# Loading the second output weight last and splitting it in eight pieces between the first squares

## The edit

The load of the second output weight moves from behind the eighth V block to the end of the loads of the head. Its split moves from the head to the first chunk: eight pieces of 256 columns, one behind every second of the first 16 squares. The wait of TensorE ahead of the first product with that weight counts one split of the second input weight and eight pieces.

```diff
+PIECE = 256
...
                 if n == 5:
                     load_q(1, 1)
-                if n == 7:
-                    sp.wait_ge(w_out1_split, 1)
-                    sp.dma_start(w_stage[0][:], w_out2).then_inc(w_out2_loaded, 16)
             sp.dma_start(v_last_sb[:], v_last).then_inc(v_loaded[KV_BLOCKS], 16)
...
             sp.dma_start(w_in1_sb[:, 0:split], w_in1[:, 0:split]).then_inc(w_in1_first_loaded, 16)
             sp.dma_start(w_in1_sb[:, split:D_FF], w_in1[:, split:D_FF]).then_inc(w_in1_loaded, 16)
+            sp.wait_ge(w_out1_split, 1)
+            sp.dma_start(w_stage[0][:], w_out2).then_inc(w_out2_loaded, 16)
...
-                        pe.wait_ge(w2_split, 2)
+                        pe.wait_ge(w2_split, 1 + D_FF // PIECE)
...
             split_probs(0)
-            pool.wait_ge(w_out2_loaded, 16)
-            split_weight(w_out2_hi[:], w_out2_lo[:], w_stage[0][:], 3, w2_split)
             round_probs(1)
...
+            def split_w_out2(piece):
+                if piece == 0:
+                    pool.wait_ge(w_out2_loaded, 16)
+                columns = slice(piece * PIECE, (piece + 1) * PIECE)
+                split_weight(w_out2_hi[:, columns], w_out2_lo[:, columns], w_stage[0][:, columns], 3 + piece, w2_split)
...
                     if there and sharing(n):
                         square_first(n)
+                    if first(i) and j % 2 == 1:
+                        split_w_out2(j // 2)
```

## The program it belongs to

```python
agent_v = softmax(scale * agents @ k.T) @ v          # 49 x 128
x = softmax(scale * q @ agents.T) @ agent_v          # 12480 x 128
h = x @ moe_w_in                                     # 12480 x 2048
g = where(h >= 1, h, where(h <= -1, 0, (h + 1)**2 / 4))
x = g @ moe_w_out                                    # 12480 x 128
g = s * maximum(x @ moe2_w_in, 0)**2 + b             # 12480 x 2048
out = g @ moe2_w_out                                 # 12480 x 128
```

## Where the time went without the edit

| | before |
|---|---|
| median of 3 runs | 1066.2 us |
| the profiled execution | 1066.97 us |
| its span | 1064.8 us |
| TensorE (PE) busy | 1045.0 us, 98% |
| VectorE (DVE) busy | 896.5 us, 84% |
| ScalarE (ACT) busy | 899.6 us, 84% |
| GpSimd (POOL) busy | 835.1 us, 78% |
| DMA moved | 36.12 MB |
| granted TensorE clock | 0.995 of full speed |

### Profiler output for the unedited kernel

How to read it: one execution, slowest core, us unless ns; L and a number is a source line. 1 busy time by engine, 2 the same in 40 slices (tenths; PEclk the granted TensorE clock), 3 DMA queues, 4 the chain that set the end, 5 groups by cost and what they waited for, 6 DMA issues and landing times.

```text
span 1064.8 us, 25622 instructions
## 1 busy us (share of the span) xinstructions
PE 1045.0 (98%) x9354; PEld 959.8 (90%) x9354; DVE 896.5 (84%) x1461; ACT 899.6 (84%) x1748; POOL 835.1 (78%) x1222
## 2 busy tenths in 40 slices
PE   8799999999999999999999999999999999999998
PEld 7667999999999999999998999999998999998886
DVE  4787888888888888888888888888888888888876
ACT  3377888888888888889889889889889888888887
POOL 1765888888888888888888888888888888888850
PEclk9999999999999999999999999999999999999999
DMA  9800000000000000000000000000000000000000
GB/s 351 320 18 18 2 28 28 2 28 28 1 29 28 4 26 28 6 24 28 9 21 28 9 21 28 8 21 28 10 20 28 9 21 28 10 10 19 2 11 19
DMA packets 14874, 36.12 MB, mean 34 GB/s; under 512 B 1936, under 2 KB 10912, under 8 KB 14368
## 3 DMA queue, kind: packets, MB, share of 16 engines
q1 hardware_dynamic: 14752, 34.50, 9.4%
HBM read 23.40 MB, written 6.39 MB: 28 GB/s over the span
## 4 chain that ended last, share of the span: by engine, by line
ACT 41%; DVE 29%; issue 16%; PE 10%; DMA 2%; POOL 1%; SPq 1%; ACTq 0%; DVEq 0%; POOLq 0%
DVE ps_h L1241 19%; ACT sb_g_hi L1019 18%; ACT sb_square L1011 15%; DVE sb_g_lo L1226 4%; ACT sb_square L1057 3%; DVE sb_y_lo L1269 2%; DVE sb_t_probs L1098 2%; PE ps_h L717 2%; ACT sb_relu L1048 2%; DVE sb_y L1264 2%; DMA sb_w_stage<-in_moe_w_out 1%; PE ps_o L762 1%; PE ps_job L737 1%; ACT sb_y_hi L1066 1%; DMA sb_kv_ring<-in_v 1%
## 5 line engine op out<-in xcount | busy, mean ns | idle before, releaser
L1372 POOL TENSOR_TENSOR sb_g_lo<-sb_square,sb_g_hi 128x500 fp32r<-128x500 f32 x376 | 478.8, 1273 | 31.4
L1241 DVE SCALAR_TENSOR_TENSOR ps_h<-sb_square,ps_h 128x500 f32<-128x500 f32 (+1 forms) x400 | 271.9, 680 | 93.4 <-ACT sb_square L1011 88.2
L1019 ACT ACTIVATE sb_g_hi<-ps_h 128x500 fp32r<-128x500 f32 (+1 forms) x400 | 235.8, 590 | 109.7 <-DVE ps_h L1241 109.6
L1226 DVE SCALAR_TENSOR_TENSOR sb_g_lo<-ps_h,sb_g_hi 128x500 fp32r<-128x500 f32 (+1 forms) x400 | 270.9, 677 | 39.2 <-ACT sb_g_hi L1019 14.8
L762 PE MATMUL ps_o<-sb_g_hi,sb_w_out_hi 64*128 64x500 f32 x746 | 290.5, 389 | 1.5 <-ACT sb_out_ring L1043 1.5
L717 PE MATMUL ps_h<-sb_y_hi,sb_w_in_hi 64*128 64x500 f32 x748 | 290.0, 388 | 0.1
L717 PE MATMUL ps_h<-sb_y_hi,sb_w_in_lo 64*128 64x500 f32 x748 | 287.7, 385 | 0.0
L717 PE MATMUL ps_h<-sb_y_lo,sb_w_in_hi 64*128 64x500 f32 x748 | 287.4, 384 | 0.0
L762 PE MATMUL ps_o<-sb_g_hi,sb_w_out_lo 64*128 64x500 f32 x746 | 287.2, 385 | 0.0
L762 PE MATMUL ps_o<-sb_g_lo,sb_w_out_hi 64*128 64x500 f32 x746 | 286.9, 385 | 0.0
L1231 DVE TENSOR_SCALAR sb_below<-ps_h 128x500 f32<-128x500 f32 (+1 forms) x376 | 252.1, 670 | 0.9 <-PE ps_h L693 0.7
(11 more groups left out here) (163 smaller groups left out, 2632.3 us busy)
## 6 DMA issues: line engine op xcount, KB each, us to landing
sb_q_ring<-in_q SPq DMA_DIRECT2D x25, 250.0 KB, 2.9
sb_kv_ring<-in_v SPq DMA_DIRECT2D x12, 512.0 KB, 14.4
out<-sb_out_ring SPq DMA_DIRECT2D x24, 250.0 KB, 2.1
sb_kv_ring<-in_k SPq DMA_DIRECT2D x11, 512.0 KB, 10.9
sb_probs_swap<-sb_probs_t SPq DMA_DIRECT2D x48, 95.7 KB
sb_w_stage<-in_moe_w_out SPq DMA_DIRECT2D x2, 1024.0 KB, 12.3
sb_w_stage<-in_moe_w_in SPq DMA_DIRECT2D x1, 1024.0 KB, 17.3
sb_w_in<-in_moe_w_in SPq DMA_DIRECT2D x1, 768.0 KB, 15.5
```

Of the source, the lines that this page charges most:

```text
L1019: nc.scalar.activation(g1_hi[:, place % SPLIT_RING, 0:width(n)], h1_bank(n, place), ACT.Relu).then_inc(g1_hi_ready, 1)
L1226: nc.vector.scalar_tensor_tensor(g1_lo[:, slot, 0:columns], h1_bank(n, place), 0.0, as_f32(g1_hi[:, slot, 0:columns]), ALU.max, ALU.subtra ...
L1241: nc.vector.scalar_tensor_tensor(h, square1[:, place % WORK_RING, 0:width(n)], 1.0, h, ALU.min, ALU.add).then_inc(g1_summed, 1)
L1372: nc.gpsimd.tensor_tensor(g2_lo[:, place % SPLIT_RING, 0:columns], square, as_f32(hi), ALU.subtract).then_inc(g2_split, 1)
```

## Timing with the edit

New time over old: 1.0018, so close to no change.

| | before | after |
|---|---|---|
| median of 18 runs each | 1067.56 us | 1070.12 us |
| the profiled execution | 1066.97 us | 1070.87 us |
| its span | 1064.8 us | 1068.8 us |
| granted TensorE clock | 0.995 | 0.992 |

The changed kernel is slightly slower: the ratio is 1.0018 with a 95% interval of 1.0009 to 1.0026, that is 1.9 us (1.0 to 2.8 us) of 1067.6 us; the medians themselves are 2.6 us apart. The change lies within the half per cent that was forecast, and on the slow side of it.

What follows compares the result with a forecast made beforehand. The prediction took the kernel, where the change acts, as bound first by loads, then by the chain of the first items. It summed 1066.2 - 1.7 (head) + 2.0 (POOL's pieces) = 1066.5 us, between 1063.5 and 1069.8.

Steps and rivals of the forecast that it cites:

- The verdict: Whole kernel: no measurable change; within 0.5% 0.92, faster by over 0.5% 0.03, slower 0.05.
- a gain in the head: TensorE no longer waits 1.33 and 0.36 us for two V blocks, so the first item starts about 1.7 us earlier.
- a slightly larger loss between the first squares: POOL sets the pace over sixteen squares; the last ends 2.2 us later, against the first, counted as 2.0 us lost.
- The sum: Whole kernel: 1066.2 - 1.7 + 2.0 = 1066.5 us.
- The price of a piece: On POOL, 0.40 + 0.76 us for 256 columns, 1.25 us with the wait between, 10 us for all eight.
- the lag of four items in front of TensorE: Between POOL's squares and TensorE: hides part of the 2.2 us by which the last square is late, leaving 2.0 us.
- The strongest way to slower: First squares: no piece fits POOL's idle time, all 10 us come on top, 1074.5 us; chance of slower 0.05.

## Afterwards

### Why the prediction was right in its verdict and low in its sum

**The main cause.** The pieces make POOL the engine that sets the pace of the first chunk. With the pieces alone and the load in its old place the kernel took 1.0031 times the time before, 3.3 us more; with every piece made twice it took 9.6 us more than with every piece once, nearly all of POOL's 10 us for them. The same pieces behind every third square, 24 squares instead of 16, left no measurable loss (1.0002, 0.9992 to 1.0012). The later load takes back about 1.3 us of the 3.3 us (load alone: 0.9988, 0.9975 to 1.0002), and the sum is near the measured 1.9 us.

**The verdict.** The prediction said no change beyond half a per cent, by a gain in the head and a slightly larger loss between the first squares. The loss is shown by the runs; the gain has the forecast sign in both comparisons that measure it, but its interval just reaches zero. The sum said 0.3 us slower; 1.9 us (1.0 to 2.8 us) were measured.

**The price of a piece.** The prediction estimated 0.40 + 0.76 us for the two operations on 256 columns from those on 2048 and 500 columns; the trace has 0.41 + 0.74 us. Eight of them make 9.2 us, where the whole split took 1.91 + 4.51 = 6.4 us: a part of each operation's time doesn't shrink with its columns. The Trainium skill, GPSIMD Engine Reference, section 3.1, names a dispatch cost for each GpSimd instruction (without a figure) beside its cost per element, and gives 4497 ns for a two-input add of 2048 fp32 columns; this trace agrees with 4.51 us for the split's subtraction of 2048 columns.

**The loss: the step that was mis-sized.** The prediction counted POOL's work up to the sixteenth square, found its end 2.2 us later, and took a little off, because "the lag of four items in front of TensorE hides part of it": 2.0 us. The profile has the sixteenth square 2.6 us later against the first, and nothing was hidden. From 50 to 102 us VectorE waits 5.7 us for POOL's squares, where it had waited 2.8 us, and TensorE's weight loads wait 6.9 us behind VectorE, where they had waited 3.3 us. And the count stopped too early: the eighth piece stands behind the sixteenth square, in front of the next ones, and the 24th square ends 3.05 us later. At one and the same clock the 24 squares took 37.8 us with only the load moved and 40.9 us with only the pieces moved, 3.1 us. So POOL's extra time came out in full; the term was 2.0 us and measured about 3.1 to 3.3 us. A likely reason is that the lag can cover one late item, while here every second item is delayed and the delays add up; no run changed the lag.

**The gain: right in kind, probably too large.** The prediction took two waits of TensorE for V blocks, 1.33 + 0.36 = 1.7 us, as the gain of the later load. They do go with it. That the gain in time comes from these two waits is read from the timelines; no run shows it by itself. But their size belonged to one execution. With the old order of loads and the pieces in the first chunk the same two waits were 0.32 + 0.24 us, because TensorE ran at half its clock for longer ahead of them and came later. So how much of the 1.7 us an execution gets back seems to depend on how early TensorE reaches these blocks; over all runs the two comparisons gave 1.3 and 1.4 us, and 0.4 and 0.8 us by the medians.

The prediction put the lateness of these blocks down to the megabyte ahead of them. The kernel before has a second cause: SyncE can't issue the weight's load until POOL has split the first weight, and the last four V blocks are issued behind it. SyncE's queue waits, 0 to 80 us:

```profile
SPq L450 <- POOL sb_w_out_lo L1333: 6.6, 1, 6.6
```

These four loads were issued from 32.4 us on; in the changed kernel all V blocks were issued by 30.6 us. The change takes away both causes, and no run separates them.

**The profiles of the two kernels alone would have misled.** Compared by themselves they say that the later load gave nothing, since the first square started at 55.23 us before and at 55.37 us after. Behind that lies TensorE's clock from 28 to 40 us, 0.86 of full speed before and 0.57 after: from its first products of the values to the turned probabilities TensorE worked without a gap in both kernels, 10.2 us before (30.51 to 40.74 us) and 12.8 us after (30.05 to 42.86 us), for the same products. The change is not what lowers this clock, as far as the runs tell: with the pieces alone and the loads in their old order it was 0.57 as well, and with the load alone 0.58. The two executions also differed from 8 to 12 us (0.60 before, 1.00 after), ahead of every load that the change moves. With one profile of each kernel that is an indication, not a proof.

**The strongest way to slower** that was named, no piece fits into idle time and all 10 us come on top, did not come for the first eight pieces, which cost 3.3 us. It is what a second dose of the same work does.

### What to carry to other kernels

Idle time of an engine between waits is room for extra work only while the engine keeps ahead of its neighbours: here some 7 of 23.6 us were idle, 8.8 us of pieces were put in ahead of the last of the sixteen squares, and what did not fit, and a little more, came out as the kernel's time. Spread such work over as many items as its deadline allows; the same eight pieces behind every third square instead of every second took the whole change, with the gain of the later load in it, back to nothing that could be measured (1.0002, 0.9992 to 1.0012). And when a wait is to be removed, ask in more than one execution how long it is.

### What the runs showed of the hardware

TensorE's granted clock in the head differed between the six profiled executions, one of each kernel, and moved the head by over a microsecond: the same products took 10.2 us from 30.51 us on before and 12.8 us from 30.05 us on in the changed kernel. Its mean from 28 to 40 us was 0.86 of full speed in the profile of the kernel before, 0.57 to 0.58 in the changed kernel, with the pieces alone, with the load alone and with a piece behind every third square, and 0.72 with every piece twice. It is at one of its two levels, 1.2 or 2.4 GHz, at a time. In the changed kernel TensorE scores its last keys at 26.2 us and has one short instruction until 30.05 us; from 30 to 38 us the clock stands at 0.50, and the eighty products from 34.39 us on take 6.80 us, where they took 6.05 us before. The Trainium skill, TensorE: Matmul & The Clock Gate, part 1, says of this that "the default state is throttled, and activity releases the throttle"; the trace agrees, with the 0.50 after that gap and 1.00 from 40 to 52 us, after products without a gap. Whether the start of a run is throttled, this trace doesn't show: the clock stands at 1.00 from 0 to 8 us. From 50 to 52 us TensorE was busy for 0.90 of 2 us, and from 54 to 58 us the clock stood at 0.50 again.

A slower partner can cost TensorE its clock in the middle of the work too. With every piece twice, TensorE waited for VectorE, which waited for the squares. It was busy for 2.33 of 4 us from 60 to 64 us and for 2.11 of 4 us from 64 to 68 us, and its clock was 0.58 from 68 to 72 us. From 60 to 100 us the clock averaged 0.83, where it was 1.00 in the changed kernel; the view by stretches of both kernels (length, busy time and instructions, granted clock, DMA share, GB/s), the changed one first:

```profile
60.00:100.00 40.00, 34.80 (x162) 1.00 0.04 12
```

```profile
60.00:100.00 40.00, 30.71 (x113) 0.83 0.00 1
```

Little of the 9.6 us of the second dose can be that clock. POOL had no wait for a square's input from its first square to its nineteenth in that kernel, so up to there its own work set the pace. From the sixteenth to the 24th square it took 2.0 us longer than in the changed kernel (17.36 against 15.39 us), 1.3 us of which are the second copy of the last piece. That leaves at most some 0.7 us for the clock, an estimate from these rows.
